# Expert weights in SBUF blocks of 256 columns, loaded in rows of 1 KB

## The edit

Each weight piece is stored as blocks of 256 columns: `[128, 4, 4, 256]` for w1 and `[128, 2, 8, 256]` for w2. A piece is loaded block by block: four transfers instead of one for w1, two for w2. The four quarters of the twelfth piece stay four transfers, each with rows cut into 1 KB runs; the halves of the last four pieces become two transfers each. A contiguous run was 4 KB (w1) or 2 KB (w2) and is 1 KB. The matmuls read two blocks of 256 columns where they read one run of 512, and the counts that they wait for are adapted.

```diff
-        w_sb = {p: wslot(f"{p[0]}_{p[1]}", slot_of[p], [128, NC, F1] if p[0] == "w1" else [128, F1 // 128, DM])
+        w_sb = {p: wslot(f"{p[0]}_{p[1]}", slot_of[p], [128, 4, NC, 256] if p[0] == "w1" else [128, 2, F1 // 128, 256])
                 for p in pieces}
+        loads_of = {p: 4 if p[0] == "w1" else 2 for p in pieces}
...
             def weight(p):
-                sp.dma_start(w_sb[p][:], t[p[0]][p[1]].rearrange("(c p) f -> p c f", p=128)).then_inc(l_w[p], 16)
+                for a in range(loads_of[p]):
+                    sp.dma_start(w_sb[p][:, a, :, :], t[p[0]][p[1]][:, 256 * a:256 * a + 256]
+                                 .rearrange("(c p) f -> p c f", p=128)).then_inc(l_w[p], 16)
...
-                sp.dma_start(w_sb[p][:, c, :], t["w1"][p[1]][128 * c:128 * c + 128, :]).then_inc(l_w[p], 16)
+                sp.dma_start(w_sb[p][:, :, c, :], t["w1"][p[1]][128 * c:128 * c + 128, :]
+                             .rearrange("p (a f) -> p a f", f=256)).then_inc(l_w[p], 16)
...
-                    sp.dma_start(w_sb[p][:, 4 * i:4 * i + 4, :], t["w2"][p[1]][512 * i:512 * i + 512, :]
-                                 .rearrange("(c p) f -> p c f", p=128)).then_inc(l_w2[p, i], 16)
+                    for a in range(2):
+                        sp.dma_start(w_sb[p][:, a, 4 * i:4 * i + 4, :],
+                                     t["w2"][p[1]][512 * i:512 * i + 512, 256 * a:256 * a + 256]
+                                     .rearrange("(c p) f -> p c f", p=128)).then_inc(l_w2[p, i], 16)
...
                             ins = pe.matmul(bank[i][32 * q:32 * q + 32, :], slot_in[:, c, :],
-                                            w_sb[p][:, c, 512 * i:512 * i + 512], start=(c == 0), stop=(c == NC - 1))
+                                            w_sb[p][:, 2 * i:2 * i + 2, c, :], start=(c == 0), stop=(c == NC - 1))
...
                         ins = pe.matmul(bank[5][32 * q:32 * q + 32, :], hT[:, c, 32 * q:32 * q + 32],
-                                        w_sb[p][:, c, :], start=(c == 0), stop=(c == 7))
+                                        w_sb[p][:, :, c, :], start=(c == 0), stop=(c == 7))
```

More of the change, by code:

```diff
@@ L472, in first @@
                             if i == 0 and c == 0:
-                                pe.wait_ge(l_w[p], 16 * (NC if p == pieces[11] else 1))
+                                pe.wait_ge(l_w[p], 16 * loads_of[p])
                             ins = pe.matmul(bank[i][32 * q:32 * q + 32, :], slot_in[:, c, :],
-                                            w_sb[p][:, c, 512 * i:512 * i + 512], start=(c == 0), stop=(c == NC - 1))
+                                            w_sb[p][:, 2 * i:2 * i + 2, c, :], start=(c == 0), stop=(c == NC - 1))
                         if c == NC - 1:
@@ L498, in second @@
                         if hf == 0 and c == 0:
-                            pe.wait_ge(l_w[p], 16)
+                            pe.wait_ge(l_w[p], 16 * loads_of[p])
                         if hf == 1 and c % 4 == 0:
-                            pe.wait_ge(l_w2[p, c // 4], 16)
+                            pe.wait_ge(l_w2[p, c // 4], 32)
                         ins = pe.matmul(bank[5][32 * q:32 * q + 32, :], hT[:, c, 32 * q:32 * q + 32],
-                                        w_sb[p][:, c, :], start=(c == 0), stop=(c == 7))
+                                        w_sb[p][:, :, c, :], start=(c == 0), stop=(c == 7))
                 ins.then_inc(s_o, 1)
```

## The program it belongs to

```python
# experts: D = 512, E = 8, 4 slots each, F = 1024
logits = x @ phi                          # 2304 x 32
d = softmax over tokens;  slot_input = (d.T @ x).reshape(8, 4, 512)
for e in range(8):
    h = np.maximum(slot_input[e] @ w1[e], 0.0)     # w1[e]: 512 x 1024
    slot_out[e] = h @ w2[e]                        # w2[e]: 1024 x 512
x = softmax over slots(logits) @ slot_out.reshape(32, 512)
# dense pair: w_in 512 x 2048, w_out 2048 x 512
h = np.maximum(x @ w_in, 0.0)
return h * h @ w_out
```

## Where the time went without the edit

| what | before |
|---|---|
| median of three runs | 439.58 us (438.51 to 440.81) |
| the profiled execution's own time | 439.44 us |
| its span | 437.6 us |
| TensorE matmul busy | 370.3 us (85%) |
| DMA queue of the kernel | 25808 packets, 71.51 MB |
| HBM read | 67.04 MB |
| span's first half, to about 219 us | attention and experts |
| second half | dense stage, TensorE at 90% or more in most slices |

### Its profile

How to read it: one execution, slowest core, us unless ns; L and a number is a source line. 1 busy time by engine, 2 the same in 40 slices (tenths; PEclk the granted TensorE clock), 3 DMA queues, 4 the chain that set the end, 5 groups by cost and what they waited for, 6 DMA issues and landing times.

```text
span 437.6 us, 10338 instructions
## 1 busy us (share of the span) xinstructions
PE 370.3 (85%) x4406; PEld 271.4 (62%) x4421; DVE 198.1 (45%) x416; ACT 176.3 (40%) x499; POOL 16.9 (4%) x22
## 2 busy tenths in 40 slices
PE   2587877787687759995575999999999999999997
PEld 1365465464465643321154888888888888888885
DVE  1366455554464663521387743444444444444230
ACT  0785456453744211012293734334434434434220
POOL 1100100000100000000004000000000000000000
PEclk9999899896989988999866999999999999999999
DMA  8929958794874997999910010000000000001001
GB/s 288 414 90 342 373 233 295 295 359 163 314 255 175 323 402 265 352 388 407 397 43 1 0 49 0 24 25 24 26 24 24 25 24 26 24 0 49 1 27 46
DMA packets 25854, 72.17 MB, mean 165 GB/s; under 512 B 2128, under 2 KB 2384, under 8 KB 25296
## 3 DMA queue, kind: packets, MB, share of 16 engines
q1 hardware_dynamic: 25808, 71.51, 44.1%
HBM read 67.04 MB, written 4.46 MB: 163 GB/s over the span
## 4 chain that ended last, share of the span: by engine, by line
PE 76%; DMA 8%; DVE 6%; issue 6%; ACT 3%; SPq 2%; ACTq 0%; DVEq 0%
PE bank L579 14%; PE bank L580 14%; PE bank L581 14%; PE bank L298 4%; DMA w_in<-w_in 4%; PE bank L308 4%; PE bank L474 4%; PE bank L322 3%; PE bank L554 3%; DMA q_sb<-qT 2%; PE bank L347 2%; PE bank L374 2%; PE bank L335 2%; PE bank L502 2%; PE bank L292 1%
## 5 line engine op out<-in xcount | busy, mean ns | idle before, releaser
L579 PE MATMUL bank<-w_hi,h_hi 128*128 128x512 f32 x272 | 108.7, 400 | 7.6 <-DVE h_lo L927 7.5
L580 PE MATMUL bank<-w_lo,h_hi 128*128 128x512 f32 x272 | 107.5, 395 | 0.0
L581 PE MATMUL bank<-w_hi,h_lo 128*128 128x512 f32 x272 | 107.2, 394 | 0.0
L686 ACT ACTIVATE relu_sb<-bank 128x512 f32<-128x512 f32 (+1 forms) x72 | 41.3, 573 | 109.2 <-PE bank L554 109.2
L925 DVE CAST h_hi<-sq_sb 128x512 fp32r<-128x512 f32 (+1 forms) x72 | 34.0, 472 | 105.7 <-ACT sq_sb L690 105.7
L579 PEld LDWEIGHTS bank<-w_hi,h_hi 128*128 128x128 f32 x272 | 52.0, 191 | 16.6 <-DVE h_lo L927 8.3
L581 PEld LDWEIGHTS bank<-w_hi,h_lo 128*128 128x128 f32 x272 | 51.9, 191 | 11.3
L580 PEld LDWEIGHTS bank<-w_lo,h_hi 128*128 128x128 f32 x272 | 52.3, 192 | 8.4
L927 DVE TENSOR_TENSOR h_lo<-sq_sb,h_hi 128x512 fp32r<-128x512 f32 (+1 forms) x72 | 47.7, 663 | 2.5
L690 ACT ACTIVATE sq_sb<-relu_sb 128x512 f32<-128x512 f32 (+1 forms) x72 | 43.8, 608 | 6.3 <-DVE h_lo L927 4.0
L595 ACT ACTIVATE p_sb<-bank,stat 128x128 f32<-128x128 f32 x128 | 45.9, 391 | 0.0
(11 more groups left out here) (134 smaller groups left out, 334.3 us busy)
## 6 DMA issues: line engine op xcount, KB each, us to landing
w<-w SPq DMA_DIRECT2D x11, 2048.0 KB, 12.9
v_sb<-v SPq DMA_DIRECT2D x16, 896.0 KB, 6.8
w<-w SPq DMA_DIRECT2D x8, 1024.0 KB, 12.4
k_sb<-kT SPq DMA_DIRECT2D x16, 336.0 KB, 6.9
y<-y_sb SPq DMA_DIRECT2D x17, 256.0 KB, 2.0
q_sb<-qT SPq DMA_DIRECT2D x16, 256.0 KB, 6.0
w_raw<-w_out SPq DMA_DIRECT2D x4, 1024.0 KB, 19.8
w_in<-w_in SPq DMA_DIRECT2D x4, 1024.0 KB, 15.0
```

The lines of the kernel that those rows point to most:

```text
L579: pe.matmul(y[:], hh, wh, start=(f == 0), stop=False)
L580: pe.matmul(y[:], hh, wl, start=False, stop=False)
L581: ins = pe.matmul(y[:], hl, wh, start=False, stop=(f == 15))
L686: act.activation(relu_sb[j % 2][:, 0:2 * w], bank[4 + j % 3][:, 0:2 * w], ACT.Relu).then_inc(s_relu, 1)
```

## Timing with the edit

Slower: a run takes 1.2% more time than it did.

| | before | after |
|---|---|---|
| median of 16 runs each, side by side | 438.66 us (435.08 to 441.85) | 443.31 us (440.61 to 447.88) |
| ratio | 1 | 1.0123 (95% interval 1.0091 to 1.0155) |
| the profiled execution's span | 437.6 us | 443.1 us |
| packets of the kernel's DMA queue | 25808 | 46816 |

The change makes the kernel 1.2% slower. The forecast was 441.5 us, 437.5 to 446. The ratios here leave disturbed executions out and the medians do not, so the two can differ by a few tenths of a per cent.

The account below looks back on a forecast made before the run. The prediction took the one load queue ahead of w_in, not TensorE, to bound the kernel where the change acts. Packet costs of 1.4 us and 0.5 us summed to 1.9 us more, 441.5 us in all, range 437.5 to 446 us.

Parts of the forecast that it names:

- The queue ahead of w_in binds, and its packets set the price: Load queue ahead of w_in: full at 388 and 400 GB/s, so slower last expert pieces delay w_in, 1.9 us in sum.
- The fixed time of a packet: Load queue: some 5 ns fixed per packet, 1.4 us for the last four w2 pieces, 0.5 us for the twelfth's quarters.
- Two blocks of 256 columns cost TensorE nothing: Expert matmuls on TensorE: the same 512 columns in two blocks still take 592 ns, so no added time.
- more transfers cost SyncE nothing that counts: Issue of loads on SyncE: extra issues cost about 0.4 us each, ahead of a queue that is full anyway.
- Earlier pieces are mostly hidden: Weight pieces before the twelfth: their extra packets mostly cost no time, since the queue has gaps before it fills.
- The other side: Load queue: better spread or earlier attention loads give 400 GB/s, 1 to 2.5 us less, 437 us; faster by over 0.5%: 0.24.
- The rival of 10 ns a packet: Load queue: a 1 KB run costs more, say 10 ns each, giving about 443.5 us; no chance of its own.

## Afterwards

### Why the prediction was right in its range and wrong in one of its parts

The main cause: 1 KB runs make the kernel 4.65 us slower (443.31 against 438.66 us), and the larger share of that comes from the six weight pieces that are loaded among attention's own loads. With 1 KB runs in those six alone the kernel took 442.51 us where before took 438.98 (ratio 1.0062, 1.0021 to 1.0102). In the profiles with 1 KB runs there, attention ended at 150.2 to 153.0 us, where with long runs it ended at 146.3 to 149.6. The routing behind it, the short stage that leads to the experts, then ran at TensorE's lower clock for most of its time and took 16.8 to 16.9 us in place of 13.6 to 13.9. The smaller share is the full load queue ahead of w_in, the first weight of the dense stage: it moves 348 GB/s in place of 388 and delivers w_in 1.9 us later, counted from the end of the first expert layer. In the time this share alone is not clear of noise: with only the last four w2 pieces in 1 KB runs the kernel took 441.01 us against 439.42 (ratio 1.0018, 0.9973 to 1.0063).

- **The queue ahead of w_in binds, and its packets set the price: right, and the size by luck.** The forecast took the last expert pieces as the path to w_in and summed 1.9 us there (at its own 5 ns a packet it would be 1.8); the two traces differ by 43.33 - 41.47 = 1.9 us in that stretch. Two errors cancel in this, as the next point shows. The queue also binds more than it did: before, the chain of waits ran through TensorE's expert matmuls until 190.85 us, and after the change it runs through the issues of the queue from 185.47 us on. Nor is the stretch known better than to half a microsecond: in the six kernels that left the last four w2 pieces in long runs it lasted 40.7 to 41.8 us. The direction of the rate was right too: 384 to 415 GB/s with 4 KB runs, 388 with 2 KB, 348 with 1 KB, and 288 to 292 when the runs were cut to 512 B.
- **The fixed time of a packet: mis-sized, and made up for elsewhere.** The forecast took 5 ns from the shares and rates of two stretches. The packet records give 47 ns for 1 KB, 84 to 86 for 2 KB and 159 for 4 KB, hence about 9 ns. The 352 further packets per engine of the late stretch (256 for the last four w2 pieces, 96 for the four quarters of the twelfth piece) would then be 3.2 us. Less came out, and the queue had room for a part of the rest: in the first 6 us of the stretch it moved 267 GB/s before and 308 after, 0.25 MB more, worth 0.6 us. The remaining 0.7 us are within the spread of the stretch.
- **Two blocks of 256 columns cost TensorE nothing, and more transfers cost SyncE nothing that counts: right.** A matmul on the weights takes 592 ns before and after. With as many transfers as the change has, but in the old long runs, the kernel took 438.1 us where before took 439.42 (ratio 0.9994).
- **"Earlier pieces are mostly hidden": wrong, and it is the step that failed.** For the first piece, the four issued from 142 us on and the four quarters of the twelfth it holds: with these alone in 1 KB runs the kernel took 438.64 us where before took 438.98. For the six pieces among attention's loads it does not hold: 442.51 us, 3.5 us that the sum put at nothing. The argument, that the queue has gaps before it fills, looked at DMA time alone, and DMA time is indeed not what costs there: cut to 512 B, with 2.6 times the extra packets, the same six pieces took 434.84 us against 438.76 (ratio 0.9928, 0.9887 to 0.9968), less and not more.
- **The other side, that shorter transfers let attention through sooner or lift the rate to 400 GB/s: not with 1 KB runs.** The rate fell, and attention ended later. With 512 B runs in the six pieces it ended earlier, in the one profile at 141.7 us in place of 149.6 before.
- **The rival of 10 ns a packet, with 443.5 us: near the time, for another reason.** Its packet price nearly holds (about 9 ns), but the late queue that it prices gave 1.9 us and not 3.9. Its time is met because the six pieces among attention's loads add their share.

So the forecast of 441.5 us came near 443.31, and its range held the time, but in part by luck. It had the queue right, with a size that two errors made, and nothing for attention. It forecast a rise of 1.9 us, and 4.65 were measured; that the two times lie only 1.8 us apart is in part the work of its base, 439.58 us, where the kernel before took 438.66 beside the change.

What stays open is why 1 KB runs in those six pieces cost time. In all three profiles with them the clock is at 0.61 to 0.63 in the mean of the routing, in the six others at 0.88 to 0.97, and the routing takes 3 us longer. But the same kernel before spread from 433.21 to 445.72 us over 29 runs, one profile of each kernel shows one case, those three are executions above their kernels' medians, and no run set the clock by itself. Nor does the clock seem to be the whole of it. With 1 KB runs in the six pieces alone, the three executions with a mean clock of 0.942 took 441.84 to 442.88 us; before, beside them, the six with 0.941 or 0.942 took 437.54 to 441.11. The pauses of TensorE put down to issue change as well (in one group of matmuls 6.0 us before, 8.7 with 1 KB runs, 4.6 with 512 B), and no run took those away alone. The step from 1 KB to 512 B also doubled the number of transfers of the six pieces, and no run has that number with long runs.

On the run length there is a rule in the Trainium skill, on the page "DMA: Bandwidth & Descriptors", section Specifications: it gives 512 B as the smallest transfer for line rate. The traces disagree: in full stretches of the same queue, 512 B runs moved 288 to 292 GB/s, 1 KB 348, 2 KB 388. The measurement decides.

### What to carry to other kernels

Where a load queue is full and a stage waits for its end, price the packets and not the bytes: read the median time of packets of two sizes from the trace, and multiply the fixed part by the further packets per engine of that stretch alone. Then look for room in that stretch that would absorb it. Loads in an earlier stage that seem hidden need a run of their own, since their effect on the engines that they run beside can be larger than their DMA time, and need not even have its sign. And set each profiled execution beside the median of its kernel before you read a difference of a few microseconds out of two profiles.

### What the runs showed of the hardware that was not expected

- A packet costs about 9 ns plus about 37 ns per KB: 9 ns for 4 B, 47 for 1 KB, 84 to 86 for 2 KB, 159 for 4 KB, 314 for 8 KB. At 512 B, in the full queue, it was 31 ns, more than that line has.
- The effect of the run length of loads beside attention isn't monotone: by the medians, the six pieces loaded there cost 3.5 us in 1 KB runs (442.51 against 438.98 us with long runs), and in 512 B runs the kernel took 3.9 us less than with long ones (434.84 against 438.76).
- TensorE's granted clock (0.50 and 1.00 of full speed, 1.2 and 2.4 GHz) goes with the time of a stage of short, dependent matmuls: the same routing needed 7.9 to 9.1 us of TensorE at mean clocks of 0.88 and more, and 12.2 to 12.4 us at 0.61 to 0.63, with VectorE at 8.1 to 8.2 us in every case.
- A full load queue can hold up the engine that issues: in the late stretch after the change the issues of 512 KB transfers followed each other every 1.46 us, about the pace of the queue, where others took 0.37 to 0.43 us. It need not: before, the 2 MB loads were issued in at most 0.50 us each, also with the DMA engines full (share 1.01 from 150 to 161 us).
